# First pair of an attention and expert kernel: scores in three pairs of banks, keys turned in other slots, a tile's blocks ahead of the third bank's in slot 1

**Profile.** The page is one execution under the profiler, slowest core; times in us unless marked ns, Lnnn a source line. Parts: engine busy times, 40 slices in busy tenths (PEclk is TensorE's granted clock), DMA queues, the critical chain, the costliest instruction groups (busy, mean ns, idle before and its releaser), DMA issues.

```text
span 1002.8 us, 24575 instructions
## 1 busy us (share of the span) xinstructions
PE 981.1 (98%) x8598; PEld 715.2 (71%) x8598; DVE 702.4 (70%) x1543; ACT 611.1 (61%) x1358; POOL 448.9 (45%) x525
## 2 busy tenths in 40 slices
PE   8899999999999999999999999989999999999997
PEld 5566666666666666557788888877888888888885
DVE  5888888888888889854799998989756324133111
ACT  5788888888888888755733443463855444244221
POOL 4877877777888777632222221161212111111101
PEclk9999999999999999999999999989999999999999
DMA  5544444444444445125000000145766615111100
GB/s 142 132 106 110 110 111 110 108 111 111 114 113 102 108 115 151 26 85 179 22 22 22 22 22 22 63 169 188 260 236 205 222 43 194 51 43 34 44 22 2
DMA packets 102321, 101.59 MB, mean 101 GB/s; under 512 B 50926, under 2 KB 71406, under 8 KB 102064
## 3 DMA queue, kind: packets, MB, share of 16 engines
q1 hardware_dynamic: 96976, 88.07, 30.0%
q0 software_dynamic: 4000, 11.28, 3.5%
q10 hardware_dynamic: 1216, 0.59, 0.2%
HBM read 74.73 MB, written 11.27 MB: 86 GB/s over the span
## 4 chain that ended last, share of the span: by engine, by line
PE 49%; ACT 1%; DVE 1%; issue 0%; DMA 0%; POOL 0%; POOLq 0%; DVEq 0%; ACTq 0%
PE wide_ps L988 10%; PE wide_ps L990 10%; PE wide_ps L989 10%; PE o_ps L990 5%; PE o_ps L988 5%; PE o_ps L989 5%; PE t_ps L1469 2%; PE t_ps L1352 1%; PE wide_ps L1427 1%; DMA x_in<-token_rows,source_rows 0%; PE wide_ps L1487 0%; ACT junk_sq L1884 0%; ACT w_split L1943 0%; DVE x_lo L1743 0%; POOL x_lo L1267 0%
## 5 line engine op out<-in xcount | busy, mean ns | idle before, releaser
L424 POOL TENSOR_SCALAR probs<-probs,shares,recips 128x576 f32<-128x576 f32 x286 | 232.4, 829 | 65.5 <-DVE recips L727 65.5
L886 ACT ACTIVATE probs<-wide_ps,lows 128x576 f32<-128x576 f32 x288 | 211.0, 737 | 57.2 <-DVE lows L701 53.8
L701 DVE TENSOR_REDUCE lows<-wide_ps 128x1 f32<-128x576 f32 x288 | 204.6, 750 | 8.5 <-PE wide_ps L580 4.2
L626 PE MATMUL pv_ps<-pt,values 128*64 128x512 f32 x576 | 155.4, 618 | 0.5 <-DVE pt L734 0.3
L1286 POOL DMA_INDIRECT out<-junk,target_rows x25 | 29.5, 1179 | 253.8 <-ACT junk L2014 253.5
L734 DVE COPY pt<-t_ps 128x512 f32<-128x512 f32 x144 | 99.2, 689 | 45.7 <-PE t_ps L527 42.7
L527 PE MATMUL t_ps<-ident,probs 64*128 64x64 f32 x2304 | 123.8, 227 | 0.2 <-DVE pt L734 0.2
L527 PEld LDWEIGHTS t_ps<-ident,probs 64*128 64x128 f32 x2304 | 104.1, 139 | 22.5 <-issue 17.9
L1837 DVE TENSOR_TENSOR y_lo<-t_ps,y_hi 128x512 fp32r<-128x512 f32 x50 | 32.2, 684 | 92.4 <-ACT y_hi L2007 92.4
L1572 DVE SCALAR_TENSOR_TENSOR junk<-x_rows,emb 128x512 f32<-128x512 f32 x128 | 94.5, 791 | 0.1
L881 ACT COPY pt<-t_ps 128x512 f32<-128x512 f32 x144 | 84.7, 588 | 15.9 <-PE t_ps L527 15.8
(11 more groups left out here) (303 smaller groups left out, 2303.7 us busy)
## 6 DMA issues: line engine op xcount, KB each, us to landing
w_raw_e<-in_moe_w SPq DMA_DIRECT2D x60, 512.0 KB, 5.4
k_raw<-in_k SPq DMA_DIRECT2D x32, 256.0 KB, 2.9
q_raw<-in_q SPq DMA_DIRECT2D x30, 256.0 KB, 4.2
qt_hi<-qx_hi SPq DMA_DIRECT2D x60, 128.0 KB, 2.9
qt_lo<-qx_lo SPq DMA_DIRECT2D x60, 128.0 KB, 2.7
token_rows<-x_rows SPq DMA_DIRECT2D x18, 256.0 KB, 2.0
values<-in_v SPq DMA_DIRECT2D x32, 128.0 KB, 2.7
values<-in_v SPq DMA_DIRECT2D x64, 64.0 KB, 2.7
```

The source lines that it names most:

```text
L424: nc.gpsimd.tensor_scalar(where, where, raises[:, par, s, c:c + 1], recips[:, par, s:s + 1], ALU.mult, ALU.mult).then_inc(norm_done if c e ...
L626: last = nc.tensor.matmul(pv_ps[rows(h), :], values[pair % 2][:, h, j, :], pt[i % 2][:, :, h * main // 2:(h + 1) * main // 2], start=(j == 0),
L701: nc.vector.tensor_reduce(lows[:, g % 2, s, c:c + 1], s_ps[c][:, :, 0:part], AX.XY, ALU.max, negate=True).then_inc(low_done[c], 1)
L886: nc.scalar.activation(two_halves(probs(g, s)[:])[:, :, columns(c)], s_ps[c][:, :, 0:part], ACT.Exp, bias=lows[:, g % 2, s, c:c + 1], scal ...
```

**Old kernel.**

| what | us |
|---|---|
| median of 3 runs (1005.59 to 1006.89) | 1006.14 |
| the profiled execution's own time | 1004.82 |
| its span in the trace | 1002.8 |
| TensorE busy | 981.1 (98% of the span) |
| VectorE busy | 702.4 (70%) |
| ScalarE busy | 611.1 (61%) |
| GpSimd busy | 448.9 (45%) |
| normalisation on GpSimd, L424, mean of one | 0.829 |

**Task.**

```python
factor = 2
scale = 1.0 / np.sqrt(D)
q_pool = q.reshape(B, H, S // factor, factor, D).mean(axis=3)
scores = scale * np.matmul(q_pool, k.transpose(0, 1, 3, 2))
scores = scores - np.max(scores, axis=-1, keepdims=True)
attn = np.exp(scores)
attn = attn / (np.sum(attn, axis=-1, keepdims=True) + 1e-09)
return np.matmul(attn, v).astype(np.float32)
```

**Modification.** The first pair's 18 score units take three pairs of banks in turn: `s_ps[0]`, `s_ps[1]` and the two banks of `t_ps`, now one tensor `t_pair`. The two pieces of the first pair that were turned into `t_ps` during slots 0 and 1 are turned into `third_ps` and `pv_ps`. For the second pair's data, turned during the first pair's slots, the slots and their order change from queries 3, first keys 5, tails 6, second keys 8 to first keys 2, tails 4, queries 5, second keys 7. GpSimd splits the first keys ahead of the first normalisation and the tails ahead of the second one. The idle products are left out in slots 0 to 4; in slots 5 to 8 there are 6 in place of 4, or 10 in place of 8. In slot 1 of every later pair in which a tile and blocks for the third bank are turned together, the first tile block goes ahead of the third bank's blocks, and ScalarE's second exponential of that slot waits for that block alone.

```diff
     kq_slots = {3: Q, 5: KA, 6: TAILS, 8: KB}
+    first_kq_slots = {2: KA, 4: TAILS, 5: Q, 7: KB}
...
-        t_ps = [ctx.enter_context(nc.psum_tensor(f"t_ps{u}", [P, BANK], F32)) for u in range(2)]
+        t_pair = ctx.enter_context(nc.psum_tensor("t_pair", [P, 2, BANK], F32))
+        t_ps = [t_pair[:, u, :] for u in range(2)]
...
+        def first_unit(s, c):
+            return 2 * s + c
+
+        def score_bank(g, s, c):
+            return s_ps[c] if g else (s_ps[0], s_ps[1], t_pair)[first_unit(s, c) % 3]
...
                 if has_third(at, s) and turned_index(at, s) is not None:
-                    low_third_phases += 1
+                    low_third_phases += 2 if s == 1 else 1
...
             for g in range(pairs):
-                normalise(g, 0)
+                if g > 0:
+                    normalise(g, 0)
                 if g + 1 < pairs:
                     split_keys(g + 1, 0, KA, 0, main)
+                if g == 0:
+                    normalise(g, 0)
+                if g == 0:
+                    split_keys(g + 1, 0, TAILS, main, half)
                 normalise(g, 1)
-                if g + 1 < pairs:
+                if 0 < g < pairs - 1:
                     split_keys(g + 1, 0, TAILS, main, half)
...
             def third_free(at, s):
+                if at == 0:
+                    pe.wait_ge(first_dve_out, 2)
...
                 for n in range(len(tiles) + count):
-                    if n < count:
-                        third_half(n, 0)
+                    if tile_first:
+                        third = n - 1 if 1 <= n <= count else None
+                        tile = 0 if n == 0 else n - count
                     else:
-                        if n == count and i > 0:
+                        third = n if n < count else None
+                        tile = n - count
+                    if third is not None:
+                        low_third = third_half(third, 0)
+                        if third == count - 1:
+                            low_third.then_inc(low_thirds, 1)
+                    else:
+                        if tile == 0 and i > 0:
                             pe.wait_ge(t_out[0], i)
-                        low_half = tile_half(n - count, 0)
-                        if n == count and thirds:
-                            low_half.then_inc(low_thirds, 1)
+                        low_half = tile_half(tile, 0)
                     if n < len(tiles):
                         high_half = tile_half(n, 1)
+                        if n == 0 and tile_first:
+                            high_half.then_inc(low_thirds, 1)
...
             def score(g, s, c):
-                if s > 0 or g > 0:
+                bank = score_bank(g, s, c)
+                if g > 0:
                     pe.wait_ge(exp_done[c], slots * g + s)
+                elif first_unit(s, c) >= 3:
+                    earlier_s, earlier_c = divmod(first_unit(s, c) - 3, 2)
+                    pe.wait_ge(exp_done[earlier_c], earlier_s + 1)
...
-                        turn_blocks(t_ps[s], kq_blocks((KB, FIRST_QB)[s]), first_turned)
+                        turn_blocks((third_ps, pv_ps)[s], kq_blocks((KB, FIRST_QB)[s]), first_turned)
...
-                    if at == 0:
-                        warm(pv_ps, 4 if s < 2 or has_kq(at, s) else 8)
+                    if at == 0 and s > full:
+                        warm(pv_ps, 6 if has_kq(at, s) else 10)
...
                         if s == 1 and at >= 2:
-                            act.wait_ge(low_thirds, low_third_count[at, s])
+                            act.wait_ge(low_thirds, low_third_count[at, s] - 1)
```

More of the change, by code:

```diff
@@ L206, in has_kq, with kq_order @@
         def has_kq(at, s):
-            return s in kq_slots and 0 <= at < pairs - 1
+            return s in (kq_slots if at else first_kq_slots) and 0 <= at < pairs - 1
         def kq_piece(at, s):
-            return kq_slots[s]
+            return (kq_slots if at else first_kq_slots)[s]
+        def kq_order(n):
+            return list((kq_slots if n > 1 else first_kq_slots).values())
+        def first_unit(s, c):
+            return 2 * s + c
+        def score_bank(g, s, c):
+            return s_ps[c] if g else (s_ps[0], s_ps[1], t_pair)[first_unit(s, c) % 3]
         def has_rest(at, s):
@@ L222, in out_count @@
         def out_count(n, piece, high=False):
-            return (len(kq_slots) + 1) * (n - 1) + piece + (1 if high else 2)
+            before = kq_order(n)[:kq_order(n).index(piece)]
+            return (len(kq_slots) + 1) * (n - 1) + len(before) + (Q in before) + (2 if piece == Q and not high else 1)
         def split_count(n, h):
@@ L243, in kq_count @@
         def kq_count(n, piece):
-            return len(kq_slots) * (n - 1) + piece + 1
+            return len(kq_slots) * (n - 1) + kq_order(n).index(piece) + 1
         def sum_count(n, piece):
@@ L527, in turn_half, with turn_phase @@
                 return nc.tensor.transpose(out, source[rows(u), :], ident[rows(u), rows(u)])
-            def turn_phase(i, thirds, third_done, low_third_phase):
+            def turn_phase(i, thirds, third_done, low_third_phase, tile_first):
                 pair, j = i // key_tiles, i % key_tiles
@@ L575, in score @@
                         for h in range(2):
-                            last = nc.tensor.matmul(s_ps[c][rows(h), u, 0:part], queries_of[rows(u), rows(h)],
+                            last = nc.tensor.matmul(bank[rows(h), u, 0:part], queries_of[rows(u), rows(h)],
                                                     keys_of[rows(u), h, columns(c)], start=True, stop=True)
@@ L579, in score @@
                     for u in range(2):
-                        last = nc.tensor.matmul(s_ps[c][:, u, 0:part], first_qt[rows(u), s, :],
+                        last = nc.tensor.matmul(bank[:, u, 0:part], first_qt[rows(u), s, :],
                                                 first_kt[rows(u), int(s > full), columns(c)], start=True, stop=True)
@@ L586, in score @@
                         for u in range(2):
-                            last = nc.tensor.matmul(s_ps[c][:, u, 0:part], queries_of[rows(u), t, :],
+                            last = nc.tensor.matmul(bank[:, u, 0:part], queries_of[rows(u), t, :],
                                                     keys_of[rows(u), h, columns(c)], start=(i == 0),
@@ L686, in _ @@
                     if i is not None:
-                        turn_phase(i, thirds, third_done, low_third_count.get((at, s)))
+                        turn_phase(i, thirds, third_done, low_third_count.get((at, s)), s == 1 and bool(thirds))
                     elif thirds:
                         turn_blocks(third_ps, thirds, third_done)
-                    if at == 0:
-                        warm(pv_ps, 4 if s < 2 or has_kq(at, s) else 8)
+                    if at == 0 and s > full:
+                        warm(pv_ps, 6 if has_kq(at, s) else 10)
                     if at == pairs and 0 <= s - in_chunks < in_chunks:
@@ L700, in lowest @@
                 dve.wait_ge(s_done[c], slots * g + s + 1)
-                nc.vector.tensor_reduce(lows[:, g % 2, s, c:c + 1], s_ps[c][:, :, 0:part], AX.XY, ALU.max,
+                nc.vector.tensor_reduce(lows[:, g % 2, s, c:c + 1], score_bank(g, s, c)[:, :, 0:part], AX.XY, ALU.max,
                                         negate=True).then_inc(low_done[c], 1)
@@ L820, in _ @@
                         dve.wait_ge(first_turned, 4)
-                        nc.vector.tensor_scalar(first_kt[:, 1, 0:main], t_ps[0][:], QUARTER, None,
+                        nc.vector.tensor_scalar(first_kt[:, 1, 0:main], third_ps[:], QUARTER, None,
                                                 ALU.mult).then_inc(first_dve_out, 1)
@@ L885, in exponentials @@
                 act.wait_ge(low_done[c], slots * g + s + 1)
-                nc.scalar.activation(two_halves(probs(g, s)[:])[:, :, columns(c)], s_ps[c][:, :, 0:part],
+                nc.scalar.activation(two_halves(probs(g, s)[:])[:, :, columns(c)], score_bank(g, s, c)[:, :, 0:part],
                                      ACT.Exp, bias=lows[:, g % 2, s, c:c + 1], scale=1.0,
@@ L961, in _ @@
                         act.wait_ge(first_turned, 5)
-                        scaled(first_qt[:, full + 1:slots, :].rearrange("p t n -> p (t n)"), t_ps[1][:]).then_inc(
+                        scaled(first_qt[:, full + 1:slots, :].rearrange("p t n -> p (t n)"), pv_ps[:]).then_inc(
                             first_act_out, 1)
```

**Estimate beforehand.** The prediction took latency to bound the first pair and a gapless TensorE the rest from about 42 us. 1006.1 minus 2.5 from the second pair's earlier start gave 1003.6; it predicted 1003.7 us, range 1002.2 to 1005.7.

**Outcome.** Change in run time: -0.71%.

| | before | after |
|---|---|---|
| median us | 1005.8 (6 runs, 1005.05 to 1006.89) | 998.65 (6 runs, 998.0 to 999.31) |
| ratio, 95% interval | | 0.9929 (0.9916 to 0.9942) |
| profiled execution, its own time | 1004.82 | 999.31 |
| its span | 1002.8 | 997.4 |

The change takes 7.15 us off the median. The two profiled executions lie closer together (5.5 us), one at the fast end of its kernel's times and one at the slow end; so what follows compares stretches within the traces.

A forecast was written before the change was run, and what follows sets the result against it.

The forecast's parts named there:

- the new order in slot 1 brings nothing: Slot 1 of later pairs: frees ScalarE a little earlier, not the bound as TensorE is busy 31.88 of 31.90 us; no gain.
- a slot of 2.48 us would fall to nearly 2 on average: First pair: a third pair of banks leaves ScalarE's work per slot; the last exponential ends about 3 us earlier.
- the split of the tails would stop being last: Before the second pair: GpSimd's split, ended at 31.19 behind the second normalisation, goes ahead of it, done near 23 us.
- the moved queries' DMAs: Before the second pair: the last of four DMAs, issued at 25.89, lands near 28.6 us and becomes the last wait.
- the start of the second pair: The second pair's first score comes at about 28.7 us instead of 31.24, 2.5 us gained.
- An earlier start is kept to the end: From about 42 us on TensorE has no gap, so the 2.5 us gained at the second pair's start stay.
- The forecast's other side, a lower clock: Behind the second pair's start: TensorE gets its lower clock for several microseconds, kernel about 1009 us; chance of slower 0.06.

**Why the prediction was wrong.**

**Main cause.** The kernel became 7.15 us faster from two separate gains: the second pair starts earlier, and in slot 1 of each later pair ScalarE, and behind it the next score, no longer waits for the third bank's blocks to be turned. The changed first pair alone took 4.7 us off the median (1001.84 against 1006.54), and in the trace 3.9 us from the first score to the first pair's product, with no further gain after that. The new order of blocks in slot 1 alone took 4.6 us off the median, and in the trace it gains about 0.25 us in each of 13 pairs, 3.3 us by the fourteenth product. In the traces the two make 7.2 us, and the changed kernel has 7.0; the medians make 9.3, but each is open by 1.7 us either way. I forecast 1003.7, a gain of 2.5; of the 5.05 us by which that was off, slot 1 makes 3.3.

**The step that failed: "for the same reason the new order in slot 1 brings nothing: it frees ScalarE a little earlier, which isn't the bound".** It was read from a window in which TensorE was busy 31.88 of 31.90 us. But a matmul's end in the trace is modelled, and the weight loads and matmuls overlap, so a wait of a fifth of a microsecond doesn't show as idle TensorE. The weight loads' row shows it: before, the second score of slot 2 idled 0.24 us for ScalarE's exponential, and that exponential idled 0.17 us for a block of TensorE's turning. After, both waits are gone and the second score comes 1.20 us after the start of the turning instead of 1.38. With the new order kept but ScalarE held back to about the old moment, both came back, and the gain per pair fell from 0.25 to 0.08 us; between the multiplications in slots 1 and 2 the 2.80 us went back to the 2.98 of before. So most of it is the circle TensorE, ScalarE, TensorE. The remaining 0.08 belongs to the other part of the new code; the instruction that gains was not isolated. The waits of the kernel before, summed over 60 to 400 us, name it: 2.2 us of ScalarE on TensorE in 13 waits, and 4.0 us of the scores' weight loads on ScalarE in 16. The prediction passed it over.

**The first pair: the waits named rightly, the slots in part, the start too small.** The forecast said that a slot of 2.48 us would fall to nearly 2 on average, so that the last exponential ends about 3 us earlier; that the split of the tails would stop being last; and that the second pair would then start on the moved queries' DMAs, landed near 28.6 us, 2.5 us earlier.

The split did stop being last. With two pairs of banks the slots were 2.48 again and the second pair began 2.2 us later; with GpSimd's old order it began 1.6 us later, released by that very split after TensorE had stood 1.68 us. So both changes were needed. The slots held only in part: the first three took 1.89 us on the mean (first scores at 8.26 and 13.93), the next five 2.48, as before, and counted from the first score the last exponential ended 1.9 us earlier, not 3. In those five slots one small VectorE subtraction stood for 1.23 us (at 14.53), the turning of the queries waited 0.40 us for ScalarE's copy out of `third_ps`, and TensorE, with the idle products, was busy for all of 24 to 28 us. Without the idle products the ninth slot began 16.00 us after the first score instead of 18.06, 0.33 us of it gained ahead of the place of the first idle product.

The term mis-sized is the start of the second pair: 2.5 us earlier by forecast, 3.23 measured from the first score. The landing of the DMAs was right (near 28.7), and the idle products ended 0.1 us behind it, so the two ended nearly together. On the traces' own time the start moved by 2.35 us (31.24 to 28.89), close to the forecast; but that leaves out that the first score came 0.88 us later in this execution than in the one of before, which is scatter.

**A term that was missing, in part by chance.** From the second pair's first score to its fifth slot took 10.41 us before (31.24 to 41.65) and 9.91 after (28.89 to 38.80), 0.5 us more gain. The fourth slot alone went from 3.26 to 2.60 us, by a wait that the last section shows. With the first pair as before and the new slot 1 alone that wait was absent too, so it belongs to the trace of before, and not surely to every execution of that kernel.

**"An earlier start is kept to the end": held in the attention.** With the first pair's part alone the lead stayed between 3.90 and 3.98 us over fourteen products. Later, at about 412 and 676 us, every other trace loses 0.2 to 0.9 us at each place against this one trace of before, whatever its edit (the one with slot 1 alone also wins 1.2 near 470 us). As the losses don't follow the edit, I take them for scatter between executions.

**The forecast's other side, a lower clock, didn't come in this execution, and its price was put far too high.** The granted clock was 1.00 from 0 to 42 us in the changed kernel. In four of the eight traces it fell to 0.50 for some 3 us around the second pair's start: with slot 1 alone (the first pair, with its idle products, as before), with the late ScalarE wait, with GpSimd's old order, and without idle products. The second pair's first three slots then took 7.73 to 7.84 us, against 7.15 to 7.31 in the four others. So the fall cost 0.4 to 0.7 us, not the 5 us that this side of the forecast had (1009 instead of 1003.7), and leaving out idle products isn't shown to bring it on.

**What to carry to other kernels.**

A busy share near 100% on TensorE doesn't prove that nothing else can gain: look at the weight loads' idle time, and at short waits that come back once per iteration, and multiply by the iterations. Where a ring of engines hands a buffer round, signal at the last instruction that must have happened, not at the end of its phase. And count leads from a common event, by a milestone that recurs: a lead that grows by a step is a gain in the loop, one that stays is a gain in the prologue. Before a fall of the clock or a lost half microsecond is put down to an edit, look whether it comes in the traces of the other kernels too.

**What the runs showed of the hardware.**

**A small VectorE operation stood until a GpSimd operation ended.** In the kernel before, `below`, a subtraction of 128x6 elements, took 0.88 us; its like at the same place in the changed kernel took 0.20. The rows of before, then of after:

```profile
37.94 1.41 POOL L435 TENSOR_TENSOR kt_lo<-kt,kt_hi 128x576 fp32r<-128x576 f32 x1
...
38.49 0.88 DVE L713 TENSOR_TENSOR below<-low,lows 128x6 f32<-128x6 f32 x1
...
39.41 0.21 ACT L910 ACTIVATE shares<-below 128x6 f32<-128x6 f32 x1 [0.35 <-DVE below L713]
```

```profile
36.32 0.20 DVE L747 TENSOR_TENSOR below<-low,lows 128x6 f32<-128x6 f32 x1
...
36.58 1.41 POOL L450 TENSOR_TENSOR kt_lo<-kt,kt_hi 128x576 fp32r<-128x576 f32 x1
```

Before, it began under GpSimd's subtraction and ended at 39.37, 0.02 us behind it (39.35); after, it ended before GpSimd's began. ScalarE waited for it, and behind ScalarE TensorE's turning of the queries came 1.01 us after the score ahead of it began (40.12, 39.11) instead of 0.51 (37.44, 36.93). The Trainium skill, page SBUF — State Buffer, section "Who interferes with whom", says that a VectorE instruction with two SBUF inputs contends with a GpSimd instruction that reads SBUF, and that their shared port pair is an exclusive lock, where issue order decides who blocks; the trace agrees (0.88 against 0.20 us).

All eight traces bear it out, at this one place, the fourth slot of the second pair:

| trace | `below`, us | fourth slot, us |
|---|---|---|
| before | 0.88 | 3.26 |
| late ScalarE wait | 1.29 | 3.67 |
| changed kernel | 0.20 | 2.60 |
| the five others | 0.17 to 0.23 | 2.54 to 2.61 |

With the late wait it ended at 37.34, and GpSimd's subtraction at 37.31. What `below` takes longer, the slot takes longer. Which of the two comes first differs between executions of nearly the same timing: the kernel with the first pair as before and the new slot 1 has 0.22 and 2.54.

**The clock can fall in one execution and not in another of the same first pair.** It was 1.00 from 28 to 36 us in the changed kernel, and 0.50 from 34 to 36 us in a kernel that differs only in a later ScalarE wait of the third and later pairs; the second pair's first three slots took 7.73 us there instead of 7.31. TensorE had been busy for 3.08 of the 4 us from 28 to 32 there, and for 3.14 in the changed kernel, so its load in that stretch doesn't tell the two apart. The Trainium skill, page TensorE: Matmul & The Clock Gate, section "What's actually happening", gives the array two states, 1.2 and 2.4 GHz; the windows with 0.50 and 1.00 agree, and those between hold a change from one to the other.
